# Passing over an expert's empty tile on TensorE: a matmul of one column in place of a drain

### What does this kernel compute?

```
N, D, E, F = 1536, 512, 8, 1024;  capacity = N // E * 2        # 384
expert_idx = argmax(x @ w_gate, axis=1)
gate_w = softmax(x @ w_gate)[i, expert_idx[i]]
for i in range(N):                       # tokens are put in their expert's rows
    e = expert_idx[i]
    if counts[e] < capacity:
        disp[e, counts[e]] = x[i]; pos[i] = counts[e]; counts[e] += 1; keep[i] = True
h = relu(einsum('ecd,edf->ecf', disp, w1))
y = einsum('ecf,efd->ecd', h, w2)
out[i] = gate_w[i] * y[expert_idx[i], pos[i]]     # kept tokens; the others are 0
```

### What does the change do?

On PE alone, `pass_over` gives way to a matmul of one column in both `Else` branches. It takes one column of the identity as weights and as moving data, writes one number to the first element of the bank that the tile's own work would have used, and carries the increment. As that bank may still be read, the branch first waits for the count that says that the tile two before has left it: `xs_lo_done` for `ext_ps`, `y_done` for `ey_ps`. ACT and DVE keep their drains.

```
+            def pass_in_order(bank, signal):
+                mm(bank[0:1, 0:1], ident[:, 0:1], ident[:, 0:1], start=True, stop=True).then_inc(signal, 1)
+
             def third_x(g):
                 with holds(pe, bits, g):
                     turn_x(g)
                 with pe.Else():
-                    pass_over(pe, xt_full)
+                    pe.wait_ge(xs_lo_done, g - 1)
+                    pass_in_order(xt_ps[g % 2], xt_full)
...
                     with holds(pe, bits, g + t):
                         down(g + t)
                     with pe.Else():
-                        pass_over(pe, y_full)
+                        if g + t >= 2:
+                            pe.wait_ge(y_done, g + t - 1)
+                        pass_in_order(y_ps[(g + t) % 2], y_full)
```

### What did one profiled run look like?

The page is one execution under the profiler, slowest core; times in us unless marked ns, Lnnn a source line. Parts: engine busy times, 40 slices in busy tenths (PEclk is TensorE's granted clock), DMA queues, the critical chain, the costliest instruction groups (busy, mean ns, idle before and its releaser), DMA issues. The chain is left out here.

```text
span 682.1 us, 12878 instructions
## 1 busy us (share of the span) xinstructions
PE 624.8 (92%) x4511; PEld 558.0 (82%) x4511; DVE 440.0 (65%) x902; ACT 404.3 (59%) x793; POOL 274.9 (40%) x242
## 2 busy tenths in 40 slices
PE   2999999999999999989999999755999999999994
PEld 2889999999999999778777888645888888987984
DVE  4688888888888888467776577532655536545620
ACT  3588888888888898455344645412554435544521
POOL 4457676767877877367441120010011010110111
PEclk9999999999999999999999999886999999999998
DMA  5576676756676630084000000007776456775300
GB/s 139 144 215 187 160 197 163 193 148 178 159 189 155 174 94 1 1 279 154 31 15 15 15 16 33 15 34 253 271 248 224 132 186 201 226 229 204 104 21 12
DMA packets 45060, 92.43 MB, mean 136 GB/s; under 512 B 10558, under 2 KB 12734, under 8 KB 44992
## 3 DMA queue, kind: packets, MB, share of 16 engines
q1 hardware_dynamic: 42112, 85.21, 42.7%
q0 software_dynamic: 2880, 6.31, 2.5%
HBM read 53.71 MB, written 18.91 MB: 106 GB/s over the span
## 5 line engine op out<-in xcount | busy, mean ns | idle before, releaser
L584 DVE TENSOR_TENSOR p_lo<-lnt_ps,p_hi 128x384 f16<-128x384 f32 x192 | 104.9, 549 | 24.9 <-ACT p_hi L450 24.9
L450 ACT ACTIVATE p_hi<-lnt_ps 128x384 f16<-128x384 f32 x192 | 91.5, 488 | 37.7 <-PE lnt_ps L703 37.1
L579 DVE TENSOR_REDUCE neg_max<-h_ps 128x1 f32<-128x768 f32 x96 | 91.6, 954 | 25.2 <-PE h_ps L692 24.6
L1249 POOL DMA_INDIRECT out<-x_t,info x24 | 26.0, 1083 | 187.6 <-ACT x_t L1258 133.0
L703 PE MATMUL lnt_ps<-consts,p_exp 128*128 128x128 f32 x576 | 93.8, 278 | 2.9 <-DVE p_lo L584 2.8
L692 PE MATMUL h_ps<-KK,QQ 128*128 128x384 f32 x384 | 92.8, 365 | 3.9 <-DMA KK<-mask_rows 3.9
L715 PE MATMUL one_ps<-v_cut,p_hi 128*128 128x192 bf16 x576 | 90.0, 246 | 0.7 <-ACT pv_sb L450 0.7
L474 ACT ACTIVATE p_exp<-h_ps,neg_max 128x768 f32<-128x768 f32 x96 | 86.6, 902 | 5.6 <-DVE neg_max L579 5.6
L716 PE MATMUL one_ps<-v_cut,p_lo 128*128 128x128 bf16 x576 | 87.4, 219 | 0.0
L703 PEld LDWEIGHTS lnt_ps<-consts,p_exp 128*128 128x128 f32 x576 | 70.2, 145 | 12.1 <-issue 6.2
L692 PEld LDWEIGHTS h_ps<-KK,QQ 128*128 128x128 f32 x384 | 64.0, 194 | 4.1 <-issue 4.1
(11 more groups left out here) (204 smaller groups left out, 1599.6 us busy)
## 6 DMA issues: line engine op xcount, KB each, us to landing
w_raw<-in_w SPq DMA_DIRECT2D x40, 512.0 KB, 4.5
x_t<-in_w SPq DMA_DIRECT2D x24, 512.0 KB, 3.6
x_sorted<-empty_row SPq DMA_DIRECT2D x24, 257.0 KB, 5.2
QQ<-qk_hi SPq DMA_DIRECT2D x32, 192.0 KB, 3.2
KK<-qk_hi SPq DMA_DIRECT2D x32, 192.0 KB, 3.6
x_t<-x_sorted SPq DMA_DIRECT2D x24, 256.0 KB, 4.6
qk<-in_qT SPq DMA_DIRECT2D x16, 192.0 KB, 4.4
qk<-in_kT SPq DMA_DIRECT2D x16, 192.0 KB, 4.5
```

Source lines behind the costliest of these rows:

```text
L450: return nc.scalar.activation(out, in_, ACT.Copy, **kw)
L579: V.tensor_reduce(neg_max[:, g % PB:g % PB + 1], both(s_ps[g % 2]), AX.XY, ALU.max, negate=True).then_inc(max_done, 1)
L584: V.tensor_tensor(p_lo[g % PB][:, TH * i:TH * (i + 1), :], t_ps[i][:, 0:HALF].rearrange("p (k q) -> p k q", q=P), p_hi[g % PB][:, TH * i:T ...
```

### How long did it take before?

| | us |
|---|---|
| median of 3 runs | 683.18 |
| lowest and highest run | 682.09, 685.51 |
| profiled execution, its own time | 683.91 |
| its span, first to last instruction | 682.1 |
| mean granted TensorE clock | 0.982 |
| PE busy in the span | 624.8 (92%) |
| PEld busy | 558.0 (82%) |
| DVE, ACT, POOL busy | 440.0, 404.3, 274.9 |
| drains in `pass_over` on PE, ACT, DVE | 15, 15, 7 |

### What happened to the run time?

Change in run time: -0.75%.

| | before | changed |
|---|---|---|
| median of 7 runs, us | 685.22 | 680.01 |
| lowest and highest | 682.09, 688.20 | 678.30, 681.61 |
| ratio | | 0.9925, 95% interval 0.9905 to 0.9945 |
| profiled execution, its own time | 683.91 | 678.30 |
| span | 682.1 | 676.5 |

The kernel is faster by 0.75%, some 5.2 us. The forecast was a gain of 7.8 us and a time of 675.4. Sign and place were right, the size was not, and the time lies above the range of 673.6 to 678.4.

The account below looks back on a forecast made before the run. PE bounds the experts, its sequencer held by twelve drains: 9.8 us lost less 2.0 for the passes gives a gain of 7.8, from the 683.18 median to 675.4 us; range 673.6 to 678.4.

Parts of the forecast that it names:

- The bound and the cost of the drains: Middle of the experts: PE sets the pace; its sequencer idles at twelve drains, which lose 9.8 us.
- The price of the pass: At the twelve passed tiles on PE: two one-column loads and matmuls cost 0.17 us a pass, 2.0 us in all.
- upper end: At each pass: two short pairs as dear as those of line 1090, 0.22 us; all twelve 2.6 us.
- The nearest row, line 1090: Gate's fp32 matmuls, 8 moving and 128 weight columns: 0.11 us a pair, taken as basis for the pass.
- The controls: Tile 8's two conditional blocks, passed with tokens and no drain: matmuls step on evenly, so branches and met waits cost nothing.
- Rival A: In the pass: the two tiny matmuls do not overlap, 0.51 us a pass, gain 3.7, time 679.5; chance 8%.
- Its neighbour: At the pass: the skill's lone-matmul rule gives 0.17 us per one-column matmul, two a pass, 4.0 us, time 677.4.
- Rival B: At the twelve places: idle time belongs to branches and code behind them, not the drain, and stays; about 683; chance 5%.
- Rival C: At passes of y: the new wait on ey_done holds PE if POOL's copies out come later; slower, 687; chance 2%.
- what is late next: In the experts with PE faster: second-layer weights and activation copies are in time, PE waits for no engine; nothing taken off.
- the first and the last drains: Before expert 0 and at tiles 22 and 23: three drains, covered or followed by nothing on PE, whose removal gives nothing.
- The range: Whole kernel: 673.6 to 678.4 us, from 674.7 less 1.1 and 676.0 plus 2.3, the three runs' spread.

Follow-up runs that it names:

- the bare drain: Changed kernel plus a drain alone (no branch, no count) in each up product for two tiles, seven places; timed once, 685.25 us.

### Why was the prediction right and wrong?

**The bound and the cost of the drains: right.** PE's sequencer behind the drains was named from the loader's waits, and the sum over twelve places was 9.8 us. Counted place by place in before it is 9.7 (4.4 at x, 5.3 at y), and when the drains went, it came back in full: the length fell by 5.9 and the passes that took their place hold 3.8.

**The price of the pass: this step failed.** "I take 0.17, the middle", with 0.22 as the upper end; it is 0.32, over the 0.3 that the prediction itself had named as a sign of being wrong. Twelve passes cost 3.8 us and not 2.0, which is 1.8 of the miss. The nearest row, line 1090, was right for what it shows: with 128 weight columns the pass costs 0.226, just the upper end. But its tiles have the width of their neighbours, and those of the pass have not. The bound assumed that a narrower load can only be cheaper. The trace of before had a row that denies it, and it was not used: the transposes of the cluster masks in the attention have 64 weight columns (128*64) amid wide ones. Timeline of PE and PEld of the kernel before:

```profile
55.32 0.49 PE L703 MATMUL lnt_ps<-consts,p_exp 128*128 128x128 f32 x3
55.74 0.52 PE L677 MATMUL one_ps<-ident,one_hot 128*64 128x128 bf16 x6
56.20 0.55 PE L703 MATMUL lnt_ps<-consts,p_exp 128*128 128x128 f32 x3
...
55.74 0.36 PEld L677 LDWEIGHTS one_ps<-ident,one_hot 128*64 128x64 bf16 x6 [0.17 <-issue]
```

The last of the first three starts 0.27, its record's length, before the group's end at 55.81, at 55.54; the next comes 0.20 later where 0.11 is the step. The last of the six starts at 56.05, and 0.15 passes to the next where their step is 0.056. That is 0.09 to 0.10 on each side, the same as on the way in at the pass. It recurs in 15 heads, 0.15 out each time and 0.20 in at 14 of them. It is not the change from fp32 to bf16: from line 703 to the first bf16 matmul of line 715, at full width, the step is mostly 0.109, as between those of line 703. Nor is a narrow tile always late, for among the six the load from the third on starts with the matmul before it. With one such price on top of the upper end the sum would have been 9.8 - 12 x (0.22 + 0.09) = 6.1 us.

**The controls: right, but silent on this.** Tile 8's passages were rightly read: branches and met waits cost nothing while the sequencer is ahead. They hold no change of layout, so they could not show this.

**Rival A** did not come about as a mechanism: tiny matmuls follow each other every 0.026 us. Its neighbour, the estimate from the Trainium skill's latency of a lone matmul (TensorE: Matmul & The Clock Gate, "Single matmul latency"), 0.33 a pass and 677.4 us, met the size almost exactly (0.32), by chance: two more matmuls cost 0.05 and one fewer saved 0.02, where that rule asks for 0.33 and 0.17. A number that agrees is no proof of its reason. The Trainium skill's rule on tiling modes (above, at 96 columns) was the one that spoke against the change, and the prediction did not weigh it; the rule gives no price.

**Rival B** fell with the result; the bare drain shows what was true in it, that half of a drain's cost here, or a little more, is the sequencer's work laid bare behind it. **Rival C** and "what is late next": no wait of the loader or of PE for DVE or ACT appears in the stretch, and the first and the last drains gave nothing, as said; the tail is unchanged.

**The range** failed for a second reason. It was hung on the median of three runs, 683.18, and a spread of 1.1 to 2.3 us around it. Seven runs have 685.22. With the gain as measured and the three-run median the time would have been 678; with the gain as forecast and the seven-run median it would have been 677.4. Both lie within the range, so it took the two errors together to leave it. Most of the spread arises ahead of the experts' first up matmul, with and without the change; the stretch table from 440 to 475 us, of the kernel before and of the one with bare drains (PE, PEld, DVE, ACT, POOL, clock):

```profile
440.00:475.00 35.00, 17.38 (x99) 14.55 (x98) 9.29 (x45) 7.80 (x15) 3.93 (x5) 0.76 0.33 112
...
440.00:475.00 35.00, 17.65 (x78) 13.43 (x76) 8.06 (x44) 6.75 (x14) 3.93 (x5) 0.65 0.20 57
```

PE is busy half of this stretch, at the transition from the dense stage to the experts, and its granted clock is partly at the lower level of 1.2 GHz: a mean of 0.76 in one execution and 0.65 in the other, 17 and 25 us of the 35 by the two levels. The first up matmul started at 470.39 and at 475.06. Over all executions profiled here it lies between 468.61 and 475.06, before the first pass that matters. The clock is not all of it: one execution with 20.8 us at the lower level before that matmul started it at 473.04, another with 22.1 us at 470.60. The rest of the cause stays open. The prediction took the three runs for the whole spread.

### What carries over to other kernels?

On TensorE keep drains out of a stream of matmuls: here one cost 0.4 us bare and about as much again, or more, with branches behind it, while a matmul that carries the count cost 0.13 to 0.4. When a stand-in instruction is put into the stream, give it its neighbours' tile width and make it cheap in another way (bf16, one moving column), and price it from rows that share its layout and its place, not only its size. For a change of under 1%, read the spread of the stages that it does not touch before setting a range.

### What did the runs show of the hardware?

- Between fp32 matmuls with 128 weight columns, one with 96 or 128 is loaded ahead (first step 0.23), one with 1 or 64 is not (0.326). A bf16 one with 128 columns is not loaded ahead either, but its first step is 0.238. The pass of two fp32 records costs 0.32 with 1 column, 0.41 with 64, 0.20 with 96 and 0.23 with 128.
- A further one-column matmul costs 0.026 us; one bf16 record of full width in a stream costs 0.13, nearly all of it the load behind it.
- A drain on TensorE in a stream of up products costs 0.38 us from matmul to matmul. The view shows 2.3 to 3.9 us for it, which is the queued work that it waits for, not its price.
- A branch of line 1182 took 0.065 to 0.427 us on TensorE's sequencer; in these runs it cost time only behind a drain.
- PE busy time can rise to the whole stretch (170.80 of 170.80) while 0.3 us is lost at each of twelve places. The loader's idle time shows the places, but not their price: 0.37 at a pass that costs 0.32, 0.28 at the bf16 pass that costs 0.13, and none at the pass with 128 columns in fp32, which costs 0.23.
